# A gated-attention kernel with two expert layers: row maxima spread by TensorE in the first four units, later attention stages beside the experts, a third g buffer, and an unrolled last stage

## What was changed

For units 0 to 3, M no longer goes through device memory: TensorE writes a causal mask into a bank of PSUM with one bf16 product (identity times mask, 512 columns), adds each head's row of M by a product of a column of the identity, broadcast, with `negM`, and ScalarE reads the exponent from PSUM (stages MAXIMA_A and MAXIMA_B, one for each half of the heads). GpSimd's ARGS and the broadcast loads stay for units 4 to 11. Scores now always use banks 2 and 3, since banks 0 and 1 hold the maxima; VALUES is cut in two halves; the lists of the four units are ordered anew with other counts of WARM. Beside the experts, units sit at slots 12 and 20 in place of 11 and 19, INTER, STATE, FINISH and the next unit's SCORE come one slot after VALUES, FADE and TRANSPOSE one slot later than before. `gbuf` has three buffers. On TensorE alone, the loop of the last stage is written out.

```diff
-CORE_IN_GROUP = (2, 11, 19, 27)
+CORE_IN_GROUP = (2, 12, 20, 27)
 OFFSETS = {ARGS: -5, CARRIED: -4, KEYS: -4, EXPS_A: -3, EXPS_B: -2, GATE: -1, WEIGH: -1,
-           VALUES: 0, INTER: 0, STATE: 0, FINISH: 0, FADE: 1, TRANSPOSE: 2}
+           VALUES_A: 0, VALUES_B: 0, INTER: 1, STATE: 1, FINISH: 1, FADE: 2, TRANSPOSE: 3}
-            events.append((u + 1, SCORE, core))
+            events.append((u + 1, SCORE, core + 1))
-ALONE_PE = ((0, SCORE), (8, WARM), (0, VALUES), (0, STATE), (1, SCORE), (3, WARM), (0, TRANSPOSE), (2, WARM),
-            (1, VALUES), (1, INTER), (1, STATE), (2, SCORE), (2, WARM), (1, TRANSPOSE), (2, WARM),
-            (2, VALUES), (2, INTER), (2, STATE), (3, SCORE), (2, WARM), (2, TRANSPOSE), (2, WARM),
-            (3, VALUES), (3, INTER), (3, STATE), (4, SCORE), (4, WARM), (3, TRANSPOSE), (5, WARM))
+ALONE_PE = ((0, MAXIMA_B), (0, SCORE), (4, WARM),
+            (0, VALUES_A), (1, MAXIMA_A), (0, VALUES_B), (1, SCORE), (1, MAXIMA_B), (0, STATE), (2, WARM),
+            (1, VALUES_A), (2, MAXIMA_A), (0, TRANSPOSE), (1, VALUES_B), (2, SCORE), (2, MAXIMA_B), (1, INTER), (1, STATE), (2, WARM),
+            (2, VALUES_A), (3, MAXIMA_A), (1, TRANSPOSE), (2, VALUES_B), (3, SCORE), (3, MAXIMA_B), (2, INTER), (2, STATE), (2, WARM),
+            (3, VALUES_A), (2, WARM), (2, TRANSPOSE), (3, WARM), (3, VALUES_B), (4, SCORE), (3, INTER), (3, STATE),
+            (7, WARM), (3, TRANSPOSE), (6, WARM))
...
+GB = 3
...
-    gbuf, _, _ = sb("gbuf", [P, 2, FB], F32)
+    gbuf, _, _ = sb("gbuf", [P, GB, FB], F32)
...
+    MAX = [bank[0], bank[1]]
...
-        return UPB[0:2] if u < UPG and u % 2 else SCO
+        return SCO
...
-            load_floors(u)
+            if u >= UPG:
+                load_floors(u)
...
+            if stage in (MAXIMA_A, MAXIMA_B):
+                half = int(stage == MAXIMA_B)
+                if u > 0:
+                    pe.wait_ge(exp_done, 2 * u - 1 + half)
+                mm(MAX[half][:, :], ident_b[:, :], mask_b[:, :], start=True, stop=False, skip_group_check=True)
+                for j in range(HALF):
+                    row = u * H + half * HALF + j
+                    last = mm(MAX[half][:, j * P:(j + 1) * P], ident[0:NROW, row:row + 1].to_broadcast([NROW, P]), negM[:, :],
+                              start=False, stop=j == HALF - 1, skip_group_check=True)
+                last.then_inc(max_done, 1)
...
-        with pe.Fori(0, 2) as r:
+        for r in range(2):
...
-                    if tile >= 2:
+                    if tile >= GB:
                         if g < HOSTS:
-                            act.wait_ge(glo_done, tile - 1)
+                            act.wait_ge(glo_done, tile - GB + 1)
...
-                last = go(pT[:, s, half, j * P:(j + 1) * P], negB[:, s, h * P:(h + 1) * P], ACT.Exp,
+                    last = go(pT[:, s, half, j * P:(j + 1) * P],
+                              MAX[half][:, j * P:(j + 1) * P] if u < UPG else negB[:, s, h * P:(h + 1) * P], ACT.Exp,
                               bias=aT[:, u * H + h:u * H + h + 1])
```

More of the change, by code:

```diff
@@ L75 @@
 GSLOTS = len(SLOTS_OF[0])
-(ARGS, EXPS_A, EXPS_B, CARRIED, KEYS, SCORE, WEIGH, INTER, STATE, FADE, GATE, VALUES, FINISH, TRANSPOSE, HI, LO,
- WARM) = range(17)
-CORE_IN_GROUP = (2, 11, 19, 27)
+(ARGS, MAXIMA_A, MAXIMA_B, EXPS_A, EXPS_B, CARRIED, KEYS, SCORE, WEIGH, INTER, STATE, FADE, GATE, VALUES_A, VALUES_B,
+ FINISH, TRANSPOSE, HI, LO, WARM) = range(20)
+CORE_IN_GROUP = (2, 12, 20, 27)
 CORE_SLOT = {UPG * (g + 1) + q: GSLOTS * g + at for g in range(HOSTS) for q, at in enumerate(CORE_IN_GROUP)}
 OFFSETS = {ARGS: -5, CARRIED: -4, KEYS: -4, EXPS_A: -3, EXPS_B: -2, GATE: -1, WEIGH: -1,
-           VALUES: 0, INTER: 0, STATE: 0, FINISH: 0, FADE: 1, TRANSPOSE: 2}
-IN_SLOT = (ARGS, CARRIED, KEYS, EXPS_A, EXPS_B, GATE, WEIGH, VALUES, SCORE, INTER, FINISH, STATE, FADE, TRANSPOSE)
+           VALUES_A: 0, VALUES_B: 0, INTER: 1, STATE: 1, FINISH: 1, FADE: 2, TRANSPOSE: 3}
+IN_SLOT = (ARGS, CARRIED, KEYS, EXPS_A, EXPS_B, GATE, WEIGH, VALUES_A, VALUES_B, INTER, SCORE, FINISH, STATE, FADE, TRANSPOSE)
 EARLY = (WEIGH,)
@@ L111 @@
 UP_PART, DOWN_PART = 0, 1
-ALONE_PE = ((0, SCORE), (8, WARM), (0, VALUES), (0, STATE), (1, SCORE), (3, WARM), (0, TRANSPOSE), (2, WARM),
-            (1, VALUES), (1, INTER), (1, STATE), (2, SCORE), (2, WARM), (1, TRANSPOSE), (2, WARM),
-            (2, VALUES), (2, INTER), (2, STATE), (3, SCORE), (2, WARM), (2, TRANSPOSE), (2, WARM),
-            (3, VALUES), (3, INTER), (3, STATE), (4, SCORE), (4, WARM), (3, TRANSPOSE), (5, WARM))
-ALONE_ACT = ((0, HI, UP_PART), (0, GATE), (0, EXPS_A), (0, EXPS_B), (1, EXPS_A), (1, EXPS_B), (0, HI, DOWN_PART),
-             (0, TRANSPOSE), (1, GATE), (2, EXPS_A), (2, EXPS_B), (1, HI, UP_PART), (1, TRANSPOSE), (2, GATE),
-             (3, EXPS_A), (3, EXPS_B), (2, TRANSPOSE), (3, GATE), (4, EXPS_A), (3, TRANSPOSE))
+ALONE_PE = ((0, MAXIMA_B), (0, SCORE), (4, WARM),
[4 more added lines that the diff above has]
+            (7, WARM), (3, TRANSPOSE), (6, WARM))
@@ L119 @@
+ALONE_ACT = ((0, EXPS_A), (0, EXPS_B), (0, HI, UP_PART), (0, GATE), (1, EXPS_A), (1, EXPS_B), (0, HI, DOWN_PART), (1, GATE),
+             (2, EXPS_A), (0, TRANSPOSE), (2, EXPS_B), (2, GATE), (3, EXPS_A), (1, TRANSPOSE), (3, EXPS_B),
+             (1, HI, UP_PART), (3, GATE), (2, TRANSPOSE), (4, EXPS_A), (3, TRANSPOSE))
 ALONE_DVE = ((0, WEIGH), (0, FINISH), (0, FADE), (1, WEIGH), (0, TRANSPOSE), (1, FINISH), (1, FADE), (2, WEIGH),
              (1, TRANSPOSE), (2, FINISH), (2, FADE), (3, WEIGH), (2, TRANSPOSE), (3, FINISH), (3, TRANSPOSE), (3, FADE))
[L121 to L124, removed]
@@ L127 @@
-LO_BESIDE = {2: ((2, UP_PART, 0), (2, UP_PART, 1)), 4: ((2, UP_PART, 2),),
-             11: ((1, DOWN_PART, 0), (1, DOWN_PART, 1)), 13: ((3, UP_PART, 0),), 15: ((3, UP_PART, 1),),
+ALONE_POOL = ((0, KEYS), (0, LO, UP_PART, 0), (1, CARRIED), (0, LO, UP_PART, 1), (1, KEYS), (0, LO, UP_PART, 2),
+              (0, LO, DOWN_PART, 0), (2, CARRIED), (2, KEYS), (0, LO, DOWN_PART, 1), (1, LO, UP_PART, 0),
+              (3, CARRIED), (3, KEYS), (4, ARGS), (1, LO, UP_PART, 1), (4, CARRIED), (4, KEYS), (1, LO, UP_PART, 2))
@@ L129 @@
+LO_BESIDE = {3: ((2, UP_PART, 0),), 5: ((2, UP_PART, 1),), 8: ((2, UP_PART, 2),),
+             11: ((1, DOWN_PART, 0), (1, DOWN_PART, 1)), 13: ((3, UP_PART, 0),), 16: ((3, UP_PART, 1),),
              17: ((3, UP_PART, 2),), 19: ((2, DOWN_PART, 0), (2, DOWN_PART, 1)),
-             24: ((3, DOWN_PART, 0),), 25: ((3, DOWN_PART, 1),)}
-HI_BESIDE = {1: (2, UP_PART), 10: (1, DOWN_PART), 11: (3, UP_PART), 18: (2, DOWN_PART), 19: (3, DOWN_PART)}
+             25: ((3, DOWN_PART, 0), (3, DOWN_PART, 1))}
@@ L132 @@
+HI_BESIDE = {2: (2, UP_PART), 10: (1, DOWN_PART), 12: (3, UP_PART), 18: (2, DOWN_PART), 24: (3, DOWN_PART)}
 KU = 3
+GB = 3
 KD = 2
@@ L188, in build @@
     g_hi, _, g_at = sb("g_hi", [P, 2, NF, FB], F32R)
-    g_lo, _, _ = sb("g_lo", [P, 2, NF, FB], F32R)
-    gbuf, _, _ = sb("gbuf", [P, 2, FB], F32)
+    g_lo, _, later_at = sb("g_lo", [P, 2, NF, FB], F32R)
+    gbuf, _, _ = sb("gbuf", [P, GB, FB], F32)
     ysum, _, _ = sb("ysum", [P, UPG, DM], F32)
@@ L228, in build @@
     mrow, at, _ = sb("mrow", [1, B, NCH, H], F32, at)
+    mask_b, later_at, _ = sb("mask_b", [P, HALF * P], BF16, later_at)
+    ident_b, later_at, _ = sb("ident_b", [P, P], BF16, later_at)
+    mask, later_at, _ = sb("mask", [P, HALF * P], F32, later_at)
     bank = [nc.alloc_psum_tensor(f"bank{i}", [P, 512], F32) for i in range(8)]
@@ L273, in build @@
     rows_clear, keys_clear, warm_set = sem("rows_clear"), sem("keys_clear"), sem("warm_set")
+    mask_made, mask_ready, aT_done, aT_ready, max_done = map(sem, ("mask_made", "mask_ready", "aT_done", "aT_ready", "max_done"))
     up_in = [sem(f"up_in{s}") for s in range(SLOTS)]
@@ L362, in _ @@
         load_qk(0)
+        load_kvo(0)
         load_up(0)
+        sp.wait_ge(rows_clear, 2)
+        load_qk(1)
         sp.wait_ge(negM_done, 1)
         sp.dma_start(floors_d.rearrange("u (h t) -> (u h) t", h=H), negM[:, :]).then_inc(floors_out, 16)
-        load_kvo(0)
         sp.wait_ge(carry_done, 1)
         sp.dma_start(carries_d.rearrange("u (h t) -> (u h) t", h=H), carry[:, :]).then_inc(carries_out, 16)
[L370 to L374, removed]
         load_kvo(1)
+        load_down(0)
         sp.wait_ge(carries_out, 16)
@@ L378, in _ @@
         load_carries(1)
-        load_down(0)
+        sp.wait_ge(floors_out, 16)
         next_unit(2)
@@ L431, in attention @@
                 pe.wait_ge(qk_in[s], 32 * (u // 2 + 1))
-                if u >= 2:
-                    pe.wait_ge(p_done, 2 * (u - 1 if u <= UPG else u))
+                if u > 0:
+                    pe.wait_ge(p_done, 2 * u)
                 for j in range(HALF):
@@ L438, in attention @@
                 last.then_inc(sco_done, 1)
[L439 to L451, removed]
+            if stage in (MAXIMA_A, MAXIMA_B):
+                half = int(stage == MAXIMA_B)
```

(79 more changed lines are left out.)

## The program it belongs to

```python
# attention: B, H, S, D = 2, 8, 768, 40
for t in range(S):
    m_new = np.maximum(f_gate[:, :, t] + m, i_gate[:, :, t])
    f_stab = np.exp(f_gate[:, :, t] + m - m_new)
    i_stab = np.exp(i_gate[:, :, t] - m_new)
    C = f_stab * C + i_stab * outer(v_t, k_t)
    n = f_stab * n + i_stab * k_t
    y[:, :, t] = sigmoid(o_t) * (C @ q_t) / max(abs(n @ q_t), 1)
# first expert layer, 320 -> 2048 -> 320
h = x @ w_in
x = (h * sigmoid(1.702 * h)) @ w_out
# four experts, 320 -> 1024 -> 320 each
p = probs / (probs.sum(-1) + 1e-9)
out = sum(p[:, e:e+1] * (relu(x @ w1[e]) @ w2[e]) for e in range(4))
```

## The kernel as it stood

| what | value |
|---|---|
| time, median of 3 runs (lowest to highest) | 624.84 us (623.41 to 625.03) |
| profiled execution: time, span | 624.42 us, 622.4 us |
| PE busy | 609.2 us (98%) |
| PEld, weight loads of PE | 545.9 us (88%) |
| DVE, ACT, POOL busy | 253.2, 168.5, 179.5 us |
| chain that ended last | PE 94% |

### Its profile

The page is one execution under the profiler, slowest core; times in us unless marked ns, Lnnn a source line. Parts: engine busy times, 40 slices in busy tenths (PEclk is TensorE's granted clock), DMA queues, the critical chain, the costliest instruction groups (busy, mean ns, idle before and its releaser), DMA issues.

```text
span 622.4 us, 9334 instructions
## 1 busy us (share of the span) xinstructions
PE 609.2 (98%) x3704; PEld 545.9 (88%) x3708; DVE 253.2 (41%) x549; ACT 168.5 (27%) x359; POOL 179.5 (29%) x125
## 2 busy tenths in 40 slices
PE   7899899999999999999999999999999999999998
PEld 3787799997998989998999999999889999999997
DVE  2443344554444574464333333333233333333332
ACT  2632456434344252222111111111021111111110
POOL 3661568624454235661202311320410000000000
PEclk7656999999998999999999999999999999999999
DMA  7784221213200012230100110111100000000012
GB/s 230 271 322 146 86 99 66 70 63 99 98 1 2 1 51 94 93 136 2 52 18 25 52 43 1 52 43 51 45 1 1 0 1 0 1 1 1 1 42 85
DMA packets 11410, 38.02 MB, mean 61 GB/s; under 512 B 1512, under 2 KB 3464, under 8 KB 11368
## 3 DMA queue, kind: packets, MB, share of 16 engines
q1 hardware_dynamic: 11368, 37.42, 17.4%
HBM read 35.35 MB, written 2.06 MB: 60 GB/s over the span
## 4 chain that ended last, share of the span: by engine, by line
PE 94%; POOL 2%; ACT 1%; issue 1%; DMA 1%; DVE 1%; SPq 0%; POOLq 0%; ACTq 0%; DVEq 0%
PE bank L493 14%; PE bank L495 14%; PE bank L494 14%; PE bank L485 10%; PE bank L484 10%; PE bank L486 10%; PE bank L481 5%; PE bank L482 5%; PE bank L448 4%; PE bank L437 3%; PE bank L457 2%; PE bank L545 1%; PE bank L466 1%; DMA up_raw<-up_d 1%; POOL g_lo L308 1%
## 5 line engine op out<-in xcount | busy, mean ns | idle before, releaser
L493 PE MATMUL bank<-dn_hi,g_lo 128*128 128x320 f32 x576 | 178.7, 310 | 0.0
L495 PE MATMUL bank<-dn_hi,g_hi 128*128 128x320 f32 x576 | 178.0, 309 | 0.0
L494 PE MATMUL bank<-dn_lo,g_hi 128*128 128x320 f32 x576 | 177.9, 309 | 0.0
L711 ACT ACTIVATE g_hi<-bank 128x512 fp32r<-128x512 f32 x96 | 57.4, 598 | 273.7 <-PE bank L486 273.7
L884 DVE SCALAR_TENSOR_TENSOR g_lo<-bank,g_hi 128x512 fp32r<-128x512 f32 x96 | 66.1, 691 | 119.4 <-ACT g_hi L711 119.4
L484 PE MATMUL bank<-xT,up_hi 128*128 128x512 f32 x288 | 112.6, 391 | 0.0
L485 PE MATMUL bank<-xT,up_lo 128*128 128x512 f32 x288 | 112.6, 391 | 0.0
L486 PE MATMUL bank<-xT,up_hi 128*128 128x512 f32 x288 | 112.5, 391 | 0.0
L493 PEld LDWEIGHTS bank<-dn_hi,g_lo 128*128 128x128 f32 x576 | 108.1, 188 | 1.7 <-DVE ysum L804 0.4
L494 PEld LDWEIGHTS bank<-dn_lo,g_hi 128*128 128x128 f32 x576 | 108.1, 188 | 1.2
L495 PEld LDWEIGHTS bank<-dn_hi,g_hi 128*128 128x128 f32 x576 | 108.1, 188 | 0.0
(11 more groups left out here) (99 smaller groups left out, 551.4 us busy)
## 6 DMA issues: line engine op xcount, KB each, us to landing
up_raw<-up_d SPq DMA_DIRECT2D x12, 768.0 KB, 5.4
dn_raw<-down_d SPq DMA_DIRECT2D x12, 640.0 KB, 3.9
negB<-floors_d SPq DMA_DIRECT2D x12, 512.0 KB, 3.9
kvo<-kvo_d SPq DMA_DIRECT2D x12, 488.0 KB, 3.6
qk<-qk_d SPq DMA_DIRECT2D x24, 160.0 KB
carB<-carries_d SPq DMA_DIRECT2D x20, 80.0 KB
out_d<-acc SPq DMA_DIRECT2D x2, 640.0 KB, 3.2
out_d<-acc SPq DMA_DIRECT2D x4, 160.0 KB, 1.8
```

Of the source, the lines that this page charges most:

```text
L493: mm(dst[:, 0:DM], g_lo[:, par, f, toks], dn_hi[s][:, f, :], start=f == 0, stop=False)
L494: mm(dst[:, 0:DM], g_hi[:, par, f, toks], dn_lo[s][:, f, :], start=False, stop=False)
L495: last = mm(dst[:, 0:DM], g_hi[:, par, f, toks], dn_hi[s][:, f, :], start=False, stop=f == NF - 1)
L711: go(g_hi[:, j % 2, f, :], UPB[f][:, :], ACT.Relu).then_inc(hi2_done, 1)
```

## Timing with the edit

The edit cost 1.5% of the run time.

The changed kernel takes 634.83 us (632.02 to 635.0) against 624.12 us for the kernel before in the same comparison: ratio 1.0154, which is the middle of its 95% interval, 1.0112 to 1.0195; the medians alone lie 10.7 us, 1.7%, apart. Executions of one kernel differ here by some 10 us, most likely because they pass through the opening with different clocks (of 25 executions of the kernel before, the fastest, 617.41 us, recorded a mean clock of 0.978 and the slowest, 628.98 us, 0.962). The profiled execution of the changed kernel took 632.02 us with a span of 630.0, against 622.4 before.

A forecast was written before the change was run, and what follows sets the result against it. The prediction took TensorE to set the pace, in the opening mostly at 1.2 GHz and from 57 us on almost without a gap. It summed 624.8 - 4 (opening) - 3 (experts and loop) = 618 us, range 609 to 630.

The forecast's parts named there:

- The first values start near 12 us: Opening, unit 0: values start near 12 us in place of 17.1, since TensorE writes the maxima; 5 us gained.
- The added products of a unit: Opening, units 1 to 3: eight f32 products, 2.0 us, and two bf16, about 0.9, per unit; 9 us at 1.2 GHz.
- About 2 us of idle TensorE: Opening: VectorE's 3.2 us gap, covered by two WARM only, leaves TensorE idle about 2 us for each of three units.
- An opening that ends between 47 us (all at 2.4 GHz) and 66 us (all at 1.2 GHz): Four units before the experts: the opening ends near 47 us at the fast clock, near 66 at the slow.
- taken as a mixture, 53 us: Opening: dense products favour the fast clock, new gaps less; a mixture ends near 53 us, 4 us earlier.
- The products' side of the weighing: Opening: the added dense products make more of the fast clock likely; no size of its own.
- The end at 47 us: Opening: with 2.4 GHz throughout it would end near 47 us.
- 3 us gained beside the experts and in the last stage: From 57 us on: a third buffer removes gbuf waits, 2.1 us, and the loop's turn, 1.4 us, goes; counted 3 us.
- The way to the other side: Opening: gaps hold 1.2 GHz through units 1 to 3, ending 8 to 9 us later; 630 us; slower overall given 0.28.

## Looking back

### Why the prediction was wrong

The main cause of the loss is the new order of TensorE's work in the four units that run alone. It takes the next unit's score and the transposes out of the time in which VectorE finishes one unit and weighs the next, so TensorE idles 2.5 to 2.9 us before the values of units 1, 2 and 3, and behind these gaps it runs at 1.2 GHz. With nothing but the gaps filled by matmuls on a constant tile the kernel took 618.4 us in place of 634.8 (two of ten executions took 628.9), and half of a unit's values 1.06 us in place of 1.9. With the score, the second half of the maxima's products and the transposes put back into the gap, and the maxima still spread by TensorE, it took 619.3 us. So the order costs about 15 us here (634.8 - 619.3 is 15.5, from two comparisons in which the kernel before took 624.1 and 622.5 us).

The traces part this cost in two. From one unit's values to the next one's the changed kernel took 16.9 us; with the same wait filled 10.7 us, at 2.4 GHz; with the score back in the gap, and so nearly without a wait, 8.1 us. Some 6 us a unit are the clock, some 2.6 us the wait itself.

The gaps do not need the added products. With a like order moved into the kernel before, which has none of them, TensorE idled about 2.5 us three times as well; three of four executions took 639.3 to 641.0 us and one 629.3, against 625.6 for the kernel before, but part of this came from seven matmuls on a constant tile that had been moved into the last unit.

Point by point:

- *The first values start near 12 us, 5 us earlier.* Right: 11.64 us in place of 17.12.
- *The added products of a unit cost TensorE as much as a score, 2.0 us at 1.2 GHz, with the masks about 2.9 us; 9 us for three units.* Right in kind, low in size: the four products of half a unit take 1.92 us at 1.2 GHz and 1.05 at 2.4, a unit's eight twice that, 3.8 and 2.1 us, where the forecast took one score, 2.0 us at 1.2 GHz. Left out for units 1 to 3 they gave back 8.1 us in the trace (630.0 to 621.9 us of span); the forecast had 6 us for them and 3 for the masks.
- *About 2 us of idle TensorE for each of three units.* Right in kind, a little low: 2.9, 2.5 and 2.5 us.
- *An opening that ends between 47 us (all at 2.4 GHz) and 66 us (all at 1.2 GHz), taken as a mixture, 53 us.* This is the step that failed. The opening ended at 66.4 us, at the slow end. The forecast weighed the added dense products against the new gaps as if they were equals, and the gaps decided. The profile before spoke against a better clock: there TensorE was busy 24.0 of the 25 us from 20 to 45 us, without a long gap, and the granted clock was 0.57 all the same; the list with three gaps in it got 0.52. The products' side of the weighing is not refuted: with them, but without the long gaps, the clock rose at about 27 us and stayed up, in one trace. The end at 47 us was wrong too: with the gaps filled the units ran at 2.4 GHz throughout and the opening ended at 52.6 us, so the 53 us taken for a mixture is what the fast clock alone gives. The forecast gives no terms for its 47 us; the products and the gaps, both taken too small, account for part of the difference.
- *3 us gained beside the experts and in the last stage.* Half of it: 565.3 us became 563.6 from the experts' start to the end. The waits for the g buffer (2.1 us) and the loop's turn (1.4 us) went as forecast, but two new waits for the low part of the weights, 2.4 us in all, came; GpSimd splits the weights in later slots now, which is their likely cause. That part alone, on the kernel before, took 621.7 us against 622.5, ratio 0.9954 (0.9915 to 0.9993).
- *The way to the other side: slow clock, opening 8 to 9 us later, 630 us.* This is what happened, with 9.35 us; the time passed the range because the gain beside the experts was taken twice as large as it is, and because three of four executions took 2.7 to 3.0 us more than the profiled one (634.7 to 635.0 against 632.0).

The Trainium skill bears on the failed step: "TensorE: Matmul & The Clock Gate", in the section "HAM oscillation — how this bites in real kernels", tells of a kernel whose matmuls start slow again in every iteration because TensorE waits for data in between. The traces here agree in kind: half of a unit's values took 1.06 us ahead of the first gap, 1.68 behind it and 1.90 behind the two others, and with the gaps filled 1.06 throughout.

What stays open is why the clock falls where it does. Gaps of other lengths were not tried; behind the two waits of 0.4 us that were left with the score back in its place, the values still took 1.06 us. The matmuls that filled the gaps ended the idling and added work at once, so the two are not told apart. And in the kernel before, the clock fell at about 29.8 us with no idling just ahead of it: a unit's values at 26.4 us ran at 2.4 GHz, the next score at 1.2.

### What to carry to other kernels

Before moving TensorE's work forward, ask what its old place covered: here a score and three transposes hid VectorE's finish, fade and weigh, and without them the wait cost twice, some 2.6 us a unit in its own length and some 6 us in the clock of what followed. Where a wait can't be closed with useful matmuls, matmuls on a constant tile that fill it can be worth their slots: here 39 of them bought back 13.8 us in the traces. Where a forecast has two levels of the clock, work out the time at each level from its terms and give each a chance of its own: here the time that was taken for a mixture, 53 us, was that of the fast level.

### What the runs showed of the hardware

The clock column can miss the slow clock. For the changed kernel with the score and the transposes put back into the gap, the stretches read:

```profile
0.00:20.00 20.00, 18.43 (x76) 12.85 (x77) 5.85 (x23) 6.82 (x15) 8.09 (x14) 1.00 0.62 202
20.00:45.00 25.00, 24.17 (x238) 21.69 (x238) 12.65 (x49) 10.53 (x32) 6.95 (x6) 1.00 0.65 226
```

The column says 1.00, while in the same trace a score at 22.68 us took 2.08 us and another at 32.38 us took 1.16: the first ran at 1.2 GHz. The duration of one and the same stage shows the level. The Trainium skill, in "TensorE: Matmul & The Clock Gate", section "Seeing it yourself", warns that the recorded clock events have been found unreliable; this trace agrees.

Also not expected: in this trace the clock came back inside the opening, on a score, products of M and matmuls on the constant tile without a gap, at about 27 us, and then stayed up through units of the same thin matmuls. In the kernel before, which has no products of M and other counts of matmuls on the constant tile, it fell back without a gap: a unit's values at 26.4 us took 1.88 us, at 2.4 GHz, and the score at 29.8 us took 2.08.
